# Operands of the third and fourth token block made by GpSimd in units 3 to 13, kept in DRAM and loaded at the change of token group

## The chip, the cores and the metric

The kernel runs on one core of one Trainium2 chip. The metric is the device time of one execution in microseconds, the median of several. A difference of about 0.2% (2.5 us here) is what such a measurement can tell from no change.

## What is computed

Three stages follow one another; the change lies in the third.

```python
def reference(**kwargs):
    attn_out = _attn_ref(q, k, v, alpha)              # gated linear attention, 4 x 8 heads, 768 steps
    x = attn_out.transpose(0, 2, 1, 3).reshape(3072, 384)
    x = _moe_ref(x=x, ...)                            # each row through the one expert of 8 that scores best
    return _moe2_ref(x=x, ...)                        # every row through all 4 experts

def _moe2_ref(x, domain_probs, w1, w2):
    p = domain_probs / (domain_probs.sum(-1, keepdims=True) + 1e-09)
    out = np.zeros((N, D), dtype=np.float32)
    for e in range(E):                                # N = 3072, D = 384, E = 4, F = 1024
        h = np.maximum(x @ w1[e], 0.0)
        out += p[:, e:e + 1] * (h @ w2[e])
    return out.astype(np.float32)
```

## The kernel before

The third stage computes in float32 by three products of rounded parts: every operand A is split into a high part (a cast) and a low part (A minus the high part), and `three` (L1024) issues hi x hi, hi x lo and lo x hi. Its 3072 rows are two token groups of two blocks of 768 rows; a block is six tiles of 128 rows. The hidden width of an expert is done in two halves. So there are 2 groups x 4 experts x 2 halves x 2 blocks = 32 **units**, u = 0 to 31; an even unit works on the first block of its group, an odd one on the second. Units 0 to 15 are token group 0 (blocks x = 0 and 1), units 16 to 31 are group 1 (blocks x = 2 and 3).

The first matrix product of a unit is a fast scheme for 3 x 3 blocks with 15 smaller products in place of 18. For it the block's rows, turned so that tokens lie along the free dimension (`raw_main` or `raw_spare`), are added up into 15 operands, `x_sums` (13 sums and two raw parts), each 128 x 256, and each is split into `x_hi` and `x_lo`. The weights get 15 operands in the same way (`a_sums`, `a_hi`, `a_lo`), once for two units. In a unit TensorE runs the 15 products (`product`, L1029, six matmuls each) and between them the six tiles of the second matrix product of the unit before (`second`, L1047, twelve matmuls each). Its order is written out by hand in `unit` (L1089): products 5, 1, 11, 7, then tile 0 of `second`, products 2 and 8, tile 1, and so on, with six such slots.

Each engine is a queue worked in order, and counters (semaphores) tie them. ScalarE copies product results out of PSUM (`n_kept`, L1425, is the first copy of a unit and marks its start in the trace), rounds the weight operands to `a_hi` (L1384) and makes `act_hi`. VectorE combines results (L2030 to L2064) and adds the second products to `acc` (L2010). GpSimd, called POOL in the rows, makes in an even unit `quad_lo` (L778) and the 12 weight sums (L698), and in an odd unit the 15 `a_lo` (L727). SyncE, called SP, issues the DMAs: weights `w1q` and `w_in`, the rows of the next group into a ring of three tiles, and the output. ScalarE's `a_hi` of an odd unit wait until the weight sums are all made (`a_summed`), and stand in its queue ahead of the copy `r_second` (L1433), which TensorE needs for its third group of products.

At the change of token group the operands of blocks 2 and 3 have to stand where those of blocks 0 and 1 stood, because two sets are all that SBUF holds. The 12 row tiles of group 1 are turned by TensorE, block 2's six in unit 13 and block 3's six in unit 16, three transposes (L1021) a tile, and copied out by ScalarE (L1337). VectorE makes the sums of block 2 from the end of unit 14 on, ScalarE casts them and GpSimd makes the low parts in unit 15; block 3 is made in units 16 and 17 (`x_work` on ScalarE, L1352, and on VectorE, L1964; `x_rests` on GpSimd, L781). `POOL_LOWS` says how many of a block's low parts are GpSimd's; the others are VectorE's (L1961). The sums may not be written before the last product of the block that used the place, which is the `product_done` wait at L1345, L1920 and L1932.

Of the kernel before, what the change touches and what calls it, by code (L numbers as in the profile page):

```python
# [32 lines left out]
P = 128  # L33
# [32 lines left out]
POOL_LOWS = [8, 7, 15, 7]  # L66


def build(nc, qka, gated, first, v, emb_t, emb, tau, w1a, w2a, probs, w1b, w2b, out):
    ctx = ExitStack()  # L70
    with ctx:
# [8 lines left out]
        y_dram = nc.dram_tensor("y_rows", (TOKENS + SLOTS, MODEL), F32).ap()  # L80

# [130 lines left out]
        r_third = sb(late, "r_third", [P, 2 * THIRD])  # L212
        ring = sb(late, "ring", [P, 3, MODEL])
        raw_main = sb(late, "raw_main", [P, KT, BLK])
# [119 lines left out]
        x_low_last = sem("x_low_last")  # L334
        product_done = sem("product_done")
# [127 lines left out]
        def _(sp):  # L463
# [125 lines left out]
            for i in range(3):  # L589
                load_ring(i)  # L590
            for q in range(2, SETS):
                quad_first(q)
                if q == 8:
                    for i in range(SUBS, SUBS + 3):
                        load_ring(i)
                if q == 9:
                    for i in range(SUBS + 3, GT):
                        load_ring(i)
                quad_second(q)
                if q == 7:  # L600
                    for i in range(3, SUBS):
                        load_ring(i)
# [18 lines left out]
        def _(pool):  # L621
# [166 lines left out]

            x_rests(0, 0, POOL_LOWS[0])
            for u in range(UNITS):  # L790
                q, _, _, _, b = unit_of(u)
                if b == 0:
# [10 lines left out]
                    if u == UNITS // 2:  # L803
                        x_rests(3, 0, 5)
                elif u == UNITS // 2 - 1:
                    a_rests(q + 1, 0, 6)
                    x_rests(2, 0, 4)
                    a_rests(q + 1, 6, 9)
                    x_rests(2, 4, 9)
                    a_rests(q + 1, 9, 12)  # L810
                    x_rests(2, 9, 12)
                    a_rests(q + 1, 12, OPS)
                    x_rests(2, 12, POOL_LOWS[2])
                elif u == UNITS // 2 + 1:
                    x_rests(3, 5, POOL_LOWS[3])
                    a_rests(q + 1, 0, OPS)
                elif q + 1 < SETS:
                    a_rests(q + 1, 0, OPS)


        @block.tensor
        def _(pe):
# [206 lines left out]
            def product(u, o, i, first=False):  # L1029
# [5 lines left out]
                if e == 0 and j == 0:  # L1035
                    x = g * BLOCKS + b
                    if at < POOL_LOWS[x]:
                        pe.wait_ge(x_low_first, lows_before(x)[0] + at + 1)
                    else:
                        pe.wait_ge(x_low_last, lows_before(x)[1] + at - POOL_LOWS[x] + 1)  # L1040
# [23 lines left out]
            def between(u, i):  # L1064

                before, after = ring_tiles(u, i)
                if before is not None:
                    pe.wait_ge(dy_used, SUBS * (u - 1) + i)
                    turn_tile(d_y[(i + 1) % 2], ring[:, before % 3, :], ring_loaded[before % 3], before // 3 + 1)
# [6 lines left out]
                if after is not None:  # L1076
                    if before is None:
                        pe.wait_ge(dy_used, SUBS * (u - 1) + i)
                    else:
                        pe.wait_ge(raw_copied, GT + before + 1)  # L1080
                    turn_tile(d_y[(i + 1) % 2], ring[:, after % 3, :], ring_loaded[after % 3], after // 3 + 1)

            def turned(u, i):

                _, after = ring_tiles(u, i)
                if after is not None:
                    pe.wait_ge(raw_copied, GT + after + 1)
# [67 lines left out]
        def _(act):  # L1155
# [184 lines left out]
            def x_highs(x, begin, end):  # L1340

                if begin == 0:
                    act.wait_ge(raw_copied, SUBS * (x + 1))
                    if x >= 2:
                        act.wait_ge(product_done, OPS * (UNITS // 2 - 3 + x))  # L1345
# [6 lines left out]
            def x_work(u, slot):  # L1352

                if u in (0, UNITS // 2):
                    x = 1 if u == 0 else 3
                    if slot == 4:
                        x_highs(x, 0, 3)
                    elif slot == 5:
                        x_highs(x, 3, 5)
                elif u in (1, UNITS // 2 + 1):  # L1360
                    x = 1 if u == 1 else 3
                    if slot == 0:
                        x_highs(x, 5, 7)
                    elif slot == 1:
                        x_highs(x, 7, 12)
                    elif slot == 2:
                        x_highs(x, 12, OPS)
                elif u == UNITS // 2 - 1:
                    if slot == 2:
                        x_highs(2, 0, 4)  # L1370
                    elif slot == 3:
                        x_highs(2, 4, 9)
                    elif slot == 4:
                        x_highs(2, 9, OPS)
# [27 lines left out]
            def kept_tile(u, i):  # L1402
# [4 lines left out]
                before, after = ring_tiles(u, i)  # L1407
                if before is not None:
# [722 lines left out]
```

## Time and profile before

| | |
|---|---|
| median of 3 runs | 1254.66 us (1254.06 to 1254.67) |
| the profiled execution, its time | 1255.4 us |
| its span, first to last instruction | 1253.6 us |
| TensorE busy | 1172.8 us, 94% |
| VectorE, ScalarE, GpSimd busy | 713.4, 548.2, 553.6 us |
| TensorE's share of the chain that ended last | 81% |
| units 0 to 31, first and last `n_kept` | 454.4 to 1215.6 us |

The profiled execution's time is 1.8 us more than its span. TensorE's busy time counts waiting inside its pipeline too, so the place of a loss is better read from the distance of the units' first copies and from the list of waits than from the share.

### The profile page before, as it was taken

The page shows a single profiled execution, that of the slowest core. Times are in us where ns is not written, and L with a number is a line of the kernel's source. Part 1 is how long each engine was busy: PE and PEld are TensorE (multiplying, and loading weights), DVE is VectorE, ACT ScalarE, POOL GpSimd, SP SyncE. Part 2 cuts the span into 40 slices and gives each one's busy share as a digit, 9 for nine tenths or more (in the row PEclk, how much of TensorE's full clock was granted, in tenths as well). Part 3 has the DMA queues.
Part 4 walks back from the last instruction along what each step waited for, and adds up shares of the span by engine and source line. Part 5 has one row for each costly group of instructions (what it writes and reads, how often), then busy time and mean ns, then how long its engine had stood idle before and what let it go on. Part 6 is the DMA issues. An engine that isn't in the chain of part 4 may idle for free.

```text
span 1253.6 us, 23474 instructions
## 1 busy us (share of the span) xinstructions
PE 1172.8 (94%) x8563; PEld 1125.3 (90%) x8564; DVE 713.4 (57%) x1165; ACT 548.2 (44%) x1140; POOL 553.6 (44%) x649
## 2 busy tenths in 40 slices
PE   7999579999999766899999999997799999999999
PEld 7788569999999766899999999997799999999998
DVE  7999644443334174555555655586555655656654
ACT  5677425455355243443444344453434434434431
POOL 4476213354322135455455445386343743653610
PEclk9999889999999977999999999999899999999999
DMA  6786412443442120211010011113010010010002
GB/s 240 263 277 228 158 62 84 158 165 104 144 138 95 59 93 1 70 46 32 26 51 26 26 51 39 52 64 103 4 51 26 26 51 26 26 51 26 27 1 76
DMA packets 54844, 101.85 MB, mean 81 GB/s; under 512 B 7696, under 2 KB 33296, under 8 KB 54752
## 3 DMA queue, kind: packets, MB, share of 16 engines
q1 hardware_dynamic: 47776, 85.07, 20.7%
q0 software_dynamic: 3520, 10.82, 2.6%
q10 hardware_dynamic: 3456, 4.72, 1.0%
q8 instruction: 59, 0.97, 0.3%
q14 instruction: 33, 0.27, 0.1%
HBM read 85.85 MB, written 14.75 MB: 80 GB/s over the span
## 4 chain that ended last, share of the span: by engine, by line
PE 81%; DVE 4%; ACT 4%; issue 3%; POOL 2%; DMA 1%; ACTq 0%; SPq 0%; DVEq 0%; POOLq 0%
PE bank L1025 19%; PE bank L1027 19%; PE bank L1026 19%; PE bank L947 3%; PE bank L949 3%; PE bank L959 3%; PE bank L948 3%; PE bank L960 3%; PE bank L961 3%; PE bank L970 2%; PE bank L849 1%; DVE x_sums L1915 1%; POOL a_sums L698 1%; PE bank L934 1%; DMA acc<-y_rows 1%
## 5 line engine op out<-in xcount | busy, mean ns | idle before, releaser
L1025 PE MATMUL bank<-x_hi,a_hi 128*128 128x256 f32 x960 | 277.3, 289 | 37.4 <-POOL x_lo L770 18.3
L1027 PE MATMUL bank<-x_hi,a_lo 128*128 128x256 f32 x960 | 275.6, 287 | 0.0
L1026 PE MATMUL bank<-x_lo,a_hi 128*128 128x256 f32 x960 | 275.3, 287 | 0.0
L1025 PE MATMUL bank<-quad_hi,act_hi 128*128 128x384 f32 x768 | 259.9, 338 | 0.0
L1026 PE MATMUL bank<-quad_lo,act_hi 128*128 128x384 f32 x768 | 258.7, 337 | 0.0
L1027 PE MATMUL bank<-quad_hi,act_lo 128*128 128x384 f32 x768 | 258.5, 337 | 0.0
L1025 PEld LDWEIGHTS bank<-x_hi,a_hi 128*128 128x128 f32 x960 | 186.4, 194 | 42.3 <-issue 34.6
L727 POOL TENSOR_TENSOR a_lo<-a_sums,a_hi 128x256 fp32r<-128x256 f32 x176 | 130.1, 755 | 162.2 <-ACT a_hi L1384 161.3
L2010 DVE SCALAR_TENSOR_TENSOR acc<-bank,pw,acc 128x384 f32<-128x384 f32 x168 | 103.6, 617 | 158.9 <-PE bank L1027 158.8
L1027 PEld LDWEIGHTS bank<-x_hi,a_lo 128*128 128x128 f32 x960 | 187.6, 195 | 0.0
L1026 PEld LDWEIGHTS bank<-x_lo,a_hi 128*128 128x128 f32 x960 | 187.0, 195 | 0.0
L1400 ACT ACTIVATE act_hi<-bank 128x512 fp32r<-128x512 f32 x160 | 95.5, 599 | 161.4 <-PE bank L1027 153.6
L1025 PEld LDWEIGHTS bank<-quad_hi,act_hi 128*128 128x128 f32 x768 | 146.6, 191 | 0.1
L1026 PEld LDWEIGHTS bank<-quad_lo,act_hi 128*128 128x128 f32 x768 | 146.5, 191 | 0.0
L1027 PEld LDWEIGHTS bank<-quad_hi,act_lo 128*128 128x128 f32 x768 | 145.4, 189 | 0.0
L778 POOL TENSOR_TENSOR quad_lo<-w_in,quad_hi 128x768 fp32r<-128x768 f32 x32 | 58.5, 1847 | 193.0 <-ACT quad_hi L1393 193.0
L2022 DVE SCALAR_TENSOR_TENSOR act_lo<-bank,act_hi 128x512 fp32r<-128x512 f32 x160 | 110.1, 689 | 26.8 <-ACT act_hi L1400 25.2
L682 POOL DMA_INDIRECT y_rows<-cum,scatter_all x27 | 26.8, 992 | 165.8 <-ACT cum L1266 165.8
L959 PE MATMUL bank<-w_hi,hid_hi 128*128 128x384 f32 x216 | 75.1, 348 | 1.9 <-DVE hid_lo L1852 1.9
L960 PE MATMUL bank<-w_lo,hid_hi 128*128 128x384 f32 x216 | 72.9, 338 | 0.0
L961 PE MATMUL bank<-w_hi,hid_lo 128*128 128x384 f32 x216 | 72.9, 337 | 0.0
L698 POOL TENSOR_TENSOR a_sums<-a_sums,w1q 128x256 f32<-128x256 f32 x96 | 71.5, 757 | 1.3
(238 smaller groups left out, 2084.0 us busy)
## 6 DMA issues: line engine op xcount, KB each, us to landing
inputs<-qka SPq DMA_DIRECT2D x24, 512.0 KB, 4.5
w1q<-w1b SPq DMA_DIRECT2D x16, 768.0 KB, 4.5
w_in<-w2b SPq DMA_DIRECT2D x16, 768.0 KB, 4.5
w_raw<-w1a SPq DMA_DIRECT2D x7, 1536.0 KB, 7.1
w_raw<-w2a SPq DMA_DIRECT2D x7, 1536.0 KB, 7.0
inputs<-gated SPq DMA_DIRECT2D x24, 256.5 KB, 3.0
vin<-v SPq DMA_DIRECT2D x24, 256.0 KB, 4.4
x_rows<-x_sb ACTq DMA_DIRECT2D x24, 192.0 KB, 2.7
```

What stands on the lines that cost most here:

```text
L698: pool.tensor_tensor(o, x, y, how).then_inc(a_summed, 1)
L727: pool.tensor_tensor(a_op(a_lo, at), a_full(ORDER[at]), a_op(a_hi, at).bitcast(F32), ALU.subtract).then_inc(a_low, 1)
L778: pool.tensor_tensor(quad_lo[q % 2][:, cols], w2_in[q % 2][:, cols], quad_hi[q % 2][:, cols].bitcast(F32), ALU.subtract).then_inc(quad_low, 1)
L959: pe.matmul(t_y[:, 0:MODEL], hid_hi[:, f, :], w2_hi[:, f, :], start=(f == 0), stop=False)
L960: pe.matmul(t_y[:, 0:MODEL], hid_hi[:, f, :], w2_lo[:, f, :], start=False, stop=False)
L961: last = pe.matmul(t_y[:, 0:MODEL], hid_lo[:, f, :], w2_hi[:, f, :], start=False, stop=(f == FT - 1))
L1025: pe.matmul(o, hi, x_hi, start=first, stop=False, skip_group_check=True)
L1026: pe.matmul(o, hi, x_lo, start=False, stop=False, skip_group_check=True)
L1027: return pe.matmul(o, lo, x_hi, start=False, stop=True, skip_group_check=True)
L1400: act.activation(act_part(act_hi, (3 * u + o) % SLOTS_ACT, r), both(source), ACT.Relu).then_inc(act_high, 1)
L2010: dve.scalar_tensor_tensor(out=row, in0=y, scalar=weight, in1=row, op0=ALU.mult, op1=ALU.add).then_inc(dy_used, 1)
L2022: dve.scalar_tensor_tensor(out=act_part(act_lo, slot, r), in0=both(source), scalar=0.0, in1=act_part(act_hi, slot, r).bitcast(F32), op0=AL ...
```

## The change

The operands of blocks 2 and 3 are no longer made on VectorE, ScalarE and GpSimd at the change of group. GpSimd makes all of them, 30 in number, in units 3 to 13: `stage_op(k)` forms one sum in a piece of the ring's memory (`stage_sum`), casts it into the high half of one of two `stage` buffers and subtracts for the low half. Counter `staged` goes up by one for each. SP stores each pair to a DRAM array `x_ops` (`keep_ops`), and GpSimd waits for the store of operand k-2 before it casts operand k. `STAGE_AT` says up to which k is done after the ordinary GpSimd work of a unit, and `STAGED` in which order. In units 14 and 15 GpSimd issues twelve DMAs (`load_ops`, six a block, 640 KB each) that bring the operands to `x_hi` and `x_lo`, a third of a block at a time, as soon as the products that used the place are done; TensorE waits for them in units 16 and 17 (`ops_loaded`).

For this the row tiles of group 1 are turned earlier: block 2's in unit 2 and block 3's in unit 8 (`ring_tile`). The ring's memory serves the sums from unit 3 on, so the load of the seventh tile (`load_ring(6)`) waits until the 15 operands of block 2 are staged, and ScalarE's first copy of block 3's tiles waits for the same.

```diff
-POOL_LOWS = [8, 7, 15, 7]
+POOL_LOWS = [8, 7]
+STAGED = (5, 11, 4, 8, 13, 14, 3, 10, 7, 12, 2, 9, 6, 1, 15)
+STAGE_AT = {3: 4, 4: 6, 5: 10, 6: 12, 7: 15, 8: 15, 9: 19, 10: 21, 11: 25, 12: 27, 13: 30}
+THREAD = OPS // 3
...
+        x_ops = nc.dram_tensor("x_ops", (BLOCKS, 2, P, OPS * THIRD), F32).ap()
...
+        stage = sb(late, "stage", [P, 2, 2, THIRD], F32R)
         ring = sb(late, "ring", [P, 3, MODEL])
+        stage_sum = ring[:, :, :].rearrange("p n d -> p (n d)")[:, 0:4 * THIRD].rearrange("p (n t) -> p n t", t=THIRD)
...
-        def ring_tiles(u, i):
-            if u == UNITS // 2 - 3:
-                return None, i
-            if u == UNITS // 2 and i < 3:
-                return SUBS + 2 * i, SUBS + 2 * i + 1
-            return None, None
+        def ring_tile(u, i):
+            return {2: i, UNITS // 4: SUBS + i}.get(u)
...
                 if i >= 3:
                     sp.wait_ge(rows_turned, GT + i - 2)
+                if i == SUBS:
+                    sp.wait_ge(staged, OPS)
                 sp.dma_start(ring[:, i % 3:i % 3 + 1, :], rows(GT + i, 1)).then_inc(ring_loaded[i % 3], 16)
...
+            def keep_ops(begin, end):
+                for k in range(begin, end):
+                    x, i = k // OPS, ORDER.index(STAGED[k % OPS])
+                    sp.wait_ge(staged, k + 1)
+                    sp.dma_start(x_ops[x, :, :, i * THIRD:(i + 1) * THIRD].rearrange("h p t -> p h t"),
+                                 stage[:, k % 2, :, :].bitcast(F32)).then_inc(op_stored[k % 2], 16)
+            kept_ops = 0
             for q in range(2, SETS):
                 quad_first(q)
+                upto = STAGE_AT.get(2 * q - 2, kept_ops + 1) - (0 if q == 8 else 1)
...
+                if q <= 8:
+                    keep_ops(kept_ops, max(upto, kept_ops))
+                    kept_ops = max(upto, kept_ops)
+                if q == 2:
+                    for i in range(3, SUBS):
+                        load_ring(i)
+                if q == 5:
+                    for i in range(SUBS, GT):
+                        load_ring(i)
                 quad_second(q)
+                if q <= 7:
+                    upto = STAGE_AT[2 * q - 1] - 1
+                    keep_ops(kept_ops, max(upto, kept_ops))
+                    kept_ops = max(upto, kept_ops)
...
+            def stage_op(k):
+                x, i = 2 + k // OPS, STAGED[k % OPS]
+                a, b, c, d = (stage_sum[:, n, :] for n in range(4))
+                def make(o, m, n, how):
+                    pool.wait_ge(stage_order, piece.now())
+                    pool.tensor_tensor(o, m, n, how).then_inc(stage_order, piece.one())
...
+                elif i == 6:
+                    make(a, b_in(x, 0, 1), b_in(x, 0, 2), ALU.add)
+                    make(a, a, b_in(x, 1, 1), ALU.add)
+                    pool.wait_ge(stage_order, piece.now())
+                    pool.tensor_scalar(a, a, -1.0, None, ALU.mult).then_inc(stage_order, piece.one())
+                else:
+                    source = b_in(x, *B_RAW[i])
+                if k >= 2:
+                    pool.wait_ge(op_stored[k % 2], 16 * (k // 2))
+                pool.wait_ge(stage_order, piece.now())
+                pool.tensor_copy(stage[:, k % 2, 0, :], source).then_inc(stage_order, piece.one())
+                pool.wait_ge(stage_order, piece.now())
+                pool.tensor_tensor(stage[:, k % 2, 1, :], source, stage[:, k % 2, 0, :].bitcast(F32),
+                                   ALU.subtract).then_inc(staged, 1)
+            def load_ops(x, part):
+                pool.wait_ge(product_done, OPS * (UNITS // 2 - BLOCKS + x) + THREAD * (part + 1))
+                span, cols = (slice(part * n, (part + 1) * n) for n in (THREAD, THREAD * THIRD))
+                for h, place in ((0, x_hi[x]), (1, x_lo[x])):
+                    pool.dma_start(place[:, span, :], x_ops[x, h, :, cols].bitcast(F32R).rearrange("p (n t) -> p n t", t=THIRD)
+                                   ).then_inc(ops_loaded[3 * x + part], 16)
...
                             a_part(q + 1, part)
-                    if u == UNITS // 2:
-                        x_rests(3, 0, 5)
+                            if u == UNITS // 2 - 2 and part % 2 == 1:
+                                if part == 1:
+                                    for i in range(2):
+                                        pool.wait_ge(op_stored[i], 16 * OPS)
+                                load_ops(0, part // 2)
                 elif u == UNITS // 2 - 1:
...
+                    for part in range(3):
+                        a_rests(q + 1, THREAD * part, THREAD * (part + 1))
+                        load_ops(1, part)
...
+                for k in range(STAGE_AT.get(u - 1, 0), STAGE_AT.get(u, 0)):
+                    stage_op(k)
...
+                if e == 0 and j == 0 and g == 1 and at % THREAD == 0:
+                    pe.wait_ge(ops_loaded[3 * b + at // THREAD], 32)
...
+                tile = ring_tile(u, i)
+                if tile is not None:
+                    pe.wait_ge(dy_used, SUBS * (u - 1) + i)
+                    turn_tile(d_y[(i + 1) % 2], ring[:, tile % 3, :], ring_loaded[tile % 3], tile // 3 + 1)
...
+                tile = ring_tile(u, i)
+                if tile is not None:
+                    if tile == SUBS:
+                        act.wait_ge(staged, OPS)
+                    keep_raw(d_y[(i + 1) % 2], 2 + tile // SUBS, tile % SUBS, GT + tile + 1)
```

On VectorE, ScalarE and GpSimd all `x_work` and `x_rests` for blocks 2 and 3 are gone.

The first place is GpSimd's queue at the end of an odd unit. Before, after the last `a_lo` of unit 7 the next row is `quad_lo` of unit 8:

```order
L727 TENSOR_TENSOR a_lo<-a_sums,a_hi 128x256 [waits a_high] x2
L727 TENSOR_TENSOR a_lo<-w1q,a_hi 128x256 [waits a_high]
L727 TENSOR_TENSOR a_lo<-a_sums,a_hi 128x256 [waits a_high] x3
L778 TENSOR_TENSOR quad_lo<-w_in,quad_hi 128x768 [waits quad_high] x2
L698 TENSOR_TENSOR a_sums<-w1q 128x256 [waits a_low,quad_w1_loaded]
```

Now operands 12, 13 and 14 stand between them in unit 7:

```order
L751 TENSOR_TENSOR a_lo<-w1q,a_hi 128x256 [waits a_high]
L751 TENSOR_TENSOR a_lo<-a_sums,a_hi 128x256 [waits a_high] x3
L822 TENSOR_TENSOR ring<-raw_main 128x256 [waits stage_order,staged]
L822 TENSOR_TENSOR ring<-ring,raw_main 128x256 [waits stage_order]
L859 TENSOR_SCALAR ring<-ring 128x256 [waits stage_order]
L865 CAST stage<-ring 128x256 [waits stage_order,op_stored0]
L867 TENSOR_TENSOR stage<-ring,stage 128x256 [waits stage_order]
L865 CAST stage<-raw_main 128x256 [waits stage_order,op_stored1,staged]
L867 TENSOR_TENSOR stage<-raw_main,stage 128x256 [waits stage_order]
L865 CAST stage<-raw_main 128x256 [waits stage_order,op_stored0,staged]
L867 TENSOR_TENSOR stage<-raw_main,stage 128x256 [waits stage_order]
L802 TENSOR_TENSOR quad_lo<-w_in,quad_hi 128x768 [waits quad_high] x2
```

Nine instructions have come in, and the last cast waits for a store of SP (`op_stored0`).

The second place is SP's queue. Before, from unit 11 on, with the ring loads in units 13 to 16 (in units 3 to 11 it held only `w1q` and `w_in` in turn):

```order
L544 DMA w1q<-w1b 128x3x512 [waits a_low]
L550 DMA w_in<-w2b 128x4x384 [waits dy_ready]
L561 DMA ring<-y_rows 128x384 [waits rows_turned] x3
L544 DMA w1q<-w1b 128x3x512 [waits a_low]
L561 DMA ring<-y_rows 128x384 [waits rows_turned] x3
L550 DMA w_in<-w2b 128x4x384 [waits dy_ready]
L568 DMA out<-acc 128x2x384 [waits dy_used] x3
L544 DMA w1q<-w1b 128x3x512 [waits a_low]
L561 DMA ring<-y_rows 128x384 [waits rows_turned] x3
```

Now, from `w_in` at the end of unit 6 to `w_in` at the end of unit 8:

```order
L556 DMA w_in<-w2b 128x4x384 [waits dy_ready]
L604 DMA x_ops<-stage 128x2x256 [waits staged] x3
L550 DMA w1q<-w1b 128x3x512 [waits a_low]
L569 DMA ring<-y_rows 128x384 [waits staged,rows_turned]
L569 DMA ring<-y_rows 128x384 [waits rows_turned] x5
L556 DMA w_in<-w2b 128x4x384 [waits dy_ready]
```

The six ring loads of the second half have come from the end of unit 13 and of unit 15 to the end of unit 7, behind stores and weights, and the first of them waits for `staged`.

The third place is GpSimd's queue in unit 14, where the weight sums of the next two units are made. Before, the twelve sums stood in one piece, here from the third to the tenth:

```order
L698 TENSOR_TENSOR a_sums<-w1q 128x256
L698 TENSOR_TENSOR a_sums<-a_sums,w1q 128x256 [waits a_summed]
L698 TENSOR_TENSOR a_sums<-w1q 128x256
L698 TENSOR_TENSOR a_sums<-a_sums,w1q 128x256 [waits a_summed]
L698 TENSOR_TENSOR a_sums<-w1q 128x256
L698 TENSOR_TENSOR a_sums<-a_sums,w1q 128x256
L698 TENSOR_TENSOR a_sums<-a_sums,w1q 128x256 [waits a_summed] x2
```

Now, from the third to the eleventh:

```order
L722 TENSOR_TENSOR a_sums<-w1q 128x256
L722 TENSOR_TENSOR a_sums<-a_sums,w1q 128x256 [waits a_summed]
L875 DMA x_hi<-x_ops 128x1280 [waits product_done,op_stored1,op_stored0]
L875 DMA x_lo<-x_ops 128x1280
L722 TENSOR_TENSOR a_sums<-w1q 128x256
L722 TENSOR_TENSOR a_sums<-a_sums,w1q 128x256 [waits a_summed]
L722 TENSOR_TENSOR a_sums<-w1q 128x256
L722 TENSOR_TENSOR a_sums<-a_sums,w1q 128x256
L875 DMA x_hi<-x_ops 128x1280 [waits product_done]
L875 DMA x_lo<-x_ops 128x1280
L722 TENSOR_TENSOR a_sums<-a_sums,w1q 128x256 [waits a_summed] x2
L722 TENSOR_TENSOR a_sums<-w1q 128x256
```

Four DMA issues stand ahead of the last sums.

## Rows read from the trace of the kernel before

**Rows 1.** Stages: busy us (instructions) of PE, PEld, DVE, ACT, POOL; clock, DMA, GB/s

```profile
690.00:720.00 30.00, 30.00 (x212) 30.00 (x211) 18.14 (x28) 11.88 (x23) 12.69 (x16) 1.00 0.09 28
870.00:880.00 10.00, 4.78 (x25) 4.81 (x26) 6.47 (x10) 2.06 (x5) 7.33 (x9) 0.66 0.61 197
880.00:900.00 20.00, 14.62 (x77) 13.87 (x76) 8.71 (x18) 8.12 (x23) 8.35 (x12) 0.83 0.00 0
```

**Rows 2.** First copy of units 13 to 18: start, duration, engine, line, out<-in [idle before]

```profile
771.07 0.59 ACT L1425 COPY n_kept<-bank 128x512 f32<-128x512 f32 x1 [2.19 <-PE bank L1027]
797.27 0.59 ACT L1425 COPY n_kept<-bank 128x512 f32<-128x512 f32 x1 [1.06 <-PE bank L1027]
820.51 0.59 ACT L1425 COPY n_kept<-bank 128x512 f32<-128x512 f32 x1 [2.20 <-PE bank L1027]
843.75 0.59 ACT L1425 COPY n_kept<-bank 128x512 f32<-128x512 f32 x1 [1.61 <-PE bank L1027]
876.88 0.59 ACT L1425 COPY n_kept<-bank 128x512 f32<-128x512 f32 x1 [1.08 <-PE bank L1027]
913.47 0.59 ACT L1425 COPY n_kept<-bank 128x512 f32<-128x512 f32 x1 [1.90 <-PE bank L1027]
```

**Rows 3.** TensorE's waits, 866 to 930 us: total us, times, longest

```profile
PE bank L1025 <- POOL x_lo L770: 8.1, 2, 5.7
PE bank L1025 <- DVE x_lo L1961: 5.6, 4, 1.9
```

**Rows 4.** GpSimd instructions of the staged kinds: timeline, then all of one line, ns

```profile
281.40 0.41 POOL L741 CAST a_hi<-a_sums 128x256 fp32r<-128x256 f32 x1
281.90 0.73 POOL L727 TENSOR_TENSOR a_lo<-a_sums,a_hi 128x256 fp32r<-128x256 f32 x1
...
L727 POOL TENSOR_TENSOR a_lo<-a_sums,a_hi x176: 717/740/1332, 253.1 to 1190.5; 128x256 fp32r<-128x256 f32 x176
```

**Rows 5.** GpSimd timeline, the last `a_lo` of unit 7 and what follows

```profile
653.05 0.73 POOL L727 TENSOR_TENSOR a_lo<-a_sums,a_hi 128x256 fp32r<-128x256 f32 x1 [2.08 <-ACT a_hi L1384]
666.18 3.65 POOL L778 TENSOR_TENSOR quad_lo<-w_in,quad_hi 128x768 fp32r<-128x768 f32 x2 [12.39 <-ACT quad_hi L1393]
```

**Rows 6.** DMA issues: count, KB each, us to landing; whole span

```profile
out<-acc SPq DMA_DIRECT2D x11, 384.0 KB, 2.5
...
out<-acc SPq DMA_DIRECT2D x2, 192.0 KB, 1.9
```

**Rows 7.** The same for 774 to 790 us (ring alone)

```profile
ring<-y_rows SPq DMA_DIRECT2D x3, 192.0 KB, 2.3
```

**Rows 8.** The same for 794 to 806 us (ring issued behind weights)

```profile
w1q<-w1b SPq DMA_DIRECT2D x1, 768.0 KB, 4.7
ring<-y_rows SPq DMA_DIRECT2D x3, 192.0 KB, 4.8
```

**Rows 9.** TensorE timeline, unit 8: first product after tile 0 of `second`

```profile
658.92 0.28 PE L1025 MATMUL bank<-x_hi,a_hi 128*128 128x256 f32 x1
```

**Rows 10.** Stages of 2 us around TensorE's longest wait, columns as in rows 1

```profile
874.00:876.00 2.00, 0.78 (x3) 0.81 (x4) 1.85 (x3) 0.47 (x2) 2.00 (x4) 0.50 1.04 390
876.00:878.00 2.00, 2.00 (x11) 2.00 (x11) 0.00 (x0) 0.59 (x1) 1.33 (x2) 0.50 0.56 204
878.00:880.00 2.00, 2.00 (x14) 2.00 (x14) 0.70 (x1) 0.67 (x2) 0.00 (x0) 0.74 0.00 0
```

**Rows 11.** GpSimd's indirect DMA issues, all of one line, ns min/median/max

```profile
L674 POOL DMA_INDIRECT xg<-x_rows,gather_all x28: 944/984/1513, 159.2 to 406.6; - x28
```

**Rows 12.** Timeline, units 4 and 5: last weight sum, casts, r_second, TensorE's next product

```profile
585.09 0.73 POOL L698 TENSOR_TENSOR a_sums<-w1q,a_sums 128x256 f32<-128x256 f32 x1
...
587.99 0.40 ACT L1384 CAST a_hi<-a_sums 128x256 fp32r<-128x256 f32 x1
590.11 0.59 ACT L1433 COPY r_second<-bank 128x512 f32<-128x512 f32 x1 [1.71 <-PE bank L1027]
...
592.71 0.28 PE L1025 MATMUL bank<-x_hi,a_hi 128*128 128x256 f32 x1
```

More of the change, by code:

```diff
@@ L334, in build @@
         x_low_last = sem("x_low_last")
+        stage_order = sem("stage_order")
+        staged = sem("staged")
+        op_stored = [sem(f"op_stored{i}") for i in range(2)]
+        ops_loaded = [sem(f"ops_loaded{i}") for i in range(BLOCKS * 3)]
         product_done = sem("product_done")
@@ L787, in a_rests @@
                     a_rest(q, at)
+            piece = Tally()
+            def stage_op(k):
[4 more added lines that the diff above has]
+                    pool.tensor_tensor(o, m, n, how).then_inc(stage_order, piece.one())
+                if k % OPS == 0:
+                    pool.wait_ge(raw_copied, SUBS * (x + 1))
+                if k >= 1:
+                    pool.wait_ge(staged, k)
+                source = {5: a, 11: b, 4: b, 8: b, 13: c, 14: b, 3: a, 10: b, 7: d, 12: a, 2: b, 9: d, 6: a}.get(i)
+                if i == 5:
+                    pool.tensor_tensor(a, b_in(x, 0, 2), b_in(x, 0, 0), ALU.subtract).then_inc(stage_order, piece.one())
+                elif i == 11:
+                    pool.tensor_scalar(b, b_in(x, 1, 2), -1.0, None, ALU.mult).then_inc(stage_order, piece.one())
+                elif i == 4:
+                    make(b, a, b_in(x, 2, 1), ALU.subtract)
+                elif i == 8:
+                    make(b, b_in(x, 1, 1), a, ALU.subtract)
+                elif i == 13:
+                    make(c, b_in(x, 2, 0), a, ALU.subtract)
+                elif i == 14:
+                    make(b, b_in(x, 1, 0), a, ALU.subtract)
+                elif i == 3:
+                    make(a, b_in(x, 0, 1), b_in(x, 2, 1), ALU.add)
+                elif i == 10:
+                    make(b, a, b_in(x, 0, 2), ALU.add)
+                elif i == 7:
+                    make(d, b_in(x, 1, 2), b_in(x, 2, 2), ALU.add)
+                    make(d, d, b, ALU.add)
+                elif i == 12:
+                    make(a, c, b_in(x, 2, 2), ALU.subtract)
+                elif i == 2:
+                    make(b, b_in(x, 1, 2), a, ALU.subtract)
+                elif i == 9:
+                    make(d, b_in(x, 1, 0), b_in(x, 1, 1), ALU.subtract)
+                    make(d, d, b, ALU.subtract)
+                elif i == 6:
[12 more added lines that the diff above has]
+                                   ALU.subtract).then_inc(staged, 1)
@@ L1064, in between @@
             def between(u, i):
[L1066 to L1069, printed above, removed]
                 if u >= 1:
@@ L1075, in between @@
                         turn_tile(d_y[tile % 2], acc[:, SUBS + tile, :], rows_loaded[3 + tile // 3], 1)
[L1076 to L1081, printed above, removed]
+                tile = ring_tile(u, i)
+                if tile is not None:
+                    pe.wait_ge(dy_used, SUBS * (u - 1) + i)
+                    turn_tile(d_y[(i + 1) % 2], ring[:, tile % 3, :], ring_loaded[tile % 3], tile // 3 + 1)
             def turned(u, i):
-                _, after = ring_tiles(u, i)
-                if after is not None:
-                    pe.wait_ge(raw_copied, GT + after + 1)
+                tile = ring_tile(u, i)
+                if tile is not None:
+                    pe.wait_ge(raw_copied, GT + tile + 1)
             def unit(u):
```

102 lines of the change are left out of this document (24 added, 78 removed).

## The prediction

> **What bounds the kernel now.** I read the stages first, then the distance of the units, then TensorE's waits, then the queues at the few places that the change touches. In a plain stretch of the third stage TensorE is busy for all of 30 us at full clock while VectorE, ScalarE and GpSimd are busy 18, 12 and 13 us: TensorE is the bound, and whatever makes it wait adds to the end. Between 870 and 900 us it is busy 19.4 us of 30, at a granted clock of 0.66 and 0.83 [rows 1]. The first copies of the units measure what that costs. Unit 14 to 15 and 15 to 16 take 23.24 us each, the plain length. Unit 16 takes 33.13, unit 17 36.59, unit 13 26.20 [rows 2]. The excess is 9.89 + 13.35 = 23.24 us at the change of group and 2.96 in unit 13. In unit 13 only the six turned tiles are extra, so 2.96 is the price of six turns; unit 16 has six too, its excess holds the same 2.96. The rest, 20.3 us, is waiting for `x_lo`, longest 5.7 us, 13.7 in this stretch [rows 3], with half clock and smaller gaps behind it. The chain is: product of unit 15 done, sums on VectorE, cast, low part, product.
>
> **What goes.** With the operands loaded from DRAM, units 16 and 17 have no sums, casts, low parts or turns, and unit 13 no turns. They fall to 23.24 us: 23.24 + 2.96 = 26.20 us are taken away. What becomes late next there? The loads. Block 2's six are issued in unit 14, two each after four, eight and twelve of the weight sums, a whole unit before their use; block 3's in unit 15 after five, ten and fifteen products, the last at its end. A block is 3.9 MB; the rate reached while PE waited is 390 GB/s [rows 10], so 10 us a block, in a unit of 23. The last third (1.3 MB, 3.4 us and a latency of 2.3 as in rows 7) is wanted by the eleventh product of unit 17, over 30 us after its issue. Hidden, with 20 us to spare.
>
> **What comes: the turns.** Six in unit 2 and six in unit 8, one in each slot as in unit 13: 2 x 2.96 = 5.92 us on TensorE. In unit 2 the first three ring loads go out where they did before, behind the last low parts of block 1, so I add no wait.
>
> **What comes: 94 GpSimd instructions (17 sums a block, 30 a block for cast and subtraction).** A cast takes 0.41 us and the instruction that depends on it starts 0.50 after it; a subtraction takes 0.73 to 0.74 [rows 4], so 0.83 with the same 0.09 of its wait. An operand with one sum is 0.83 + 0.50 + 0.83 = 2.16 us. Sign changes (`tensor_scalar`) are not in the trace: between the cast's 0.50 and the sum's 0.83, I take 0.50, one source being read. The fullest odd units, 5 and 11, get four operands with 13 instructions, 3 x 2.16 + 2.99 = 9.5 us. Room: GpSimd stands idle for 12.39 us from the last `a_lo` to `quad_lo` [rows 5]. Hidden. In even units the two operands come after the weight sums and push the `a_lo` back by up to 5.2 us; those are wanted only by the next unit, and GpSimd has gaps of 2 us before them. Behind the stores in SP's queue stands `w1q`, which now goes out 7.3 us later than the last `a_lo` (three operands); with 4.7 us to land [rows 8] it is there 12.0 us after, and GpSimd reads it after `quad_lo`, 12.39 + 3.65 us after [rows 5]. Hidden by 4 us. No staged instruction lies beside VectorE's one SBUF-to-SBUF operation of a unit, which comes near the unit's end, so I count no slowing there; if it met, the worst GpSimd subtraction, 1.33 against 0.74 [rows 4], bounds it.
>
> **What comes: one wait that is not hidden.** TensorE turns the seventh tile in unit 8 after the first tile of `second`, at 658.92 in the time of the trace before [rows 9]. The tile's place in the ring is free only after operand 14. GpSimd ends unit 7's last `a_lo` at 653.78 [rows 5]. Operand 12: two sums, a sign change, cast, subtraction, 0.83 + 0.83 + 0.50 + 0.50 + 0.83 = 3.49, to 657.27. Its store, 256 KB between rows of 192 and 384 KB, takes 1.9 to 2.5 [rows 6], I take 2.2: landed at 659.5. Operand 13, a raw part, 1.33, to 658.6. Operand 14 may cast only when that store has landed: 659.6 + 1.33 = 660.9. SP then issues the ring load. Alone it lands in 2.3 [rows 7], at 663.2; but 768 KB of `w1q` go out just ahead, at about 659.1, land at 663.8, and a ring tile behind such a load lands with it or just after, 4.8 against 4.7 [rows 8]: 664.0. TensorE stands from 658.92 to 664.0, **5.1 us**. Behind it in its queue is all of unit 8, and ScalarE waits with it. From below: with the store hidden and no `w1q` ahead the tile is there at 662.2, 3.3 us; from above: nine instructions at 1.33 each [rows 4] end at 665.8, and 4.8 behind a load gives 670.6, 11.7 us.
>
> The clock adds to it. After the 5.7 us wait of before [rows 3] the clock was 0.50 when work resumed at 875.22, and it was 0.74 on the mean of 878 to 880, so at the lower level (1.2 GHz) until 879.04 [rows 10]: 3.82 us at half speed lose **1.9 us**. I take the same here; nothing if the wait stays short, twice that if a second drop follows, as the 0.83 of 880 to 900 shows can be [rows 1].
>
> **What comes: twelve DMA issues on GpSimd.** Four stand ahead of the last weight sums in unit 14. A plain issue is not in the trace; an indirect one takes 0.98 us, at most 1.51 [rows 11]. From below nothing, from above 1.51. I take 0.98: the sums are ready 3.9 us later. In the plain pair of units they are ready at 585.82, four casts take 1.3 us and `r_second` 0.59, and TensorE wants that at 592.71 [rows 12]: room of 592.71 - 585.82 - 1.3 - 0.6 = 5.0 us. 3.9 fits with 1.1 to spare; four at 1.51 are 6.0, a wait of 1.0 and perhaps 1.9 of clock.
>
> **Sum.** 26.20 - 5.92 - 5.1 - 1.9 = 13.3 us less. The profiled execution took 1255.4, so 1242.1 by itself; it lay 0.74 above the median, which gives 1254.66 - 13.3 = **1241.4 us**. With the bounds of the wait in unit 8 (3.3 and no clock loss, 11.7 and 3.8) its own range is 1237.7 to 1249.9.
>
> **Rivals.** First, no wait in unit 8: if the sums or the ring go faster than I reckon, or if TensorE comes later to the seventh tile. For it speaks only that it is a matter of 5 us; against it that GpSimd cannot begin before 653.78 and needs 9 dependent instructions and a DMA, with TensorE there 5.1 us after the start. It gives 1254.66 - 20.28 = 1234.4.
>
> Second, the DMA issues on GpSimd take longer than the indirect ones. Then `a_sums` come late in unit 15, ScalarE's queue stops at its first `a_hi`, and `r_second` behind it. The point is 5.0 / 4 = 1.25 us an issue; at 1.51, the longest row, 1.0 + 1.9 more, 1244.3; at 2.5 us 5.0 + 1.9, 1248.3. For it: four issues stand in one piece of serial work. Against it: the median of 28 rows is 0.98. The Trainium skill (SBUF — State Buffer, section "SBUF: two separate sides") says that GpSimd writes the descriptors of its own DMAs through ports that it shares with VectorE, is shut out while a VectorE operation in a two-port mode runs, and gives 0.62 us alone against 3.1 beside such a copy. No run here shows a plain issue; by 3.1 us four issues would be 7.4 us too late, 1254.66 - 13.3 + 7.4 + 1.9 = 1250.7 as an estimate.
>
> Third, part of the gain at the change of group stays away, because the loads crowd the weights and the output, or something else is late there: if one of the two units keeps its excess without turns (6.9 or 13.35, mean 10), about 1251.
>
> Fourth, on the other side: slower. Every staged instruction takes 1.5 us or more, by waits for stores and for its own results. From the 12.39 us and the 5.0 us of room, 13 instructions make TensorE wait from 17.4 / 13 = 1.34 us each. At 1.5 units 5 and 11 lose 2.1 each, 3 and 9 (12 instructions) 0.6 each, and unit 8 waits 9 x (1.5 - 0.68) = 7.4 longer: 12.8, with the clock of two or three such waits 1.9 each, 17.5: 1258.9. Only the largest row, 1.33, comes near it.
>
> **Chances.** Forecast 0.62, no wait 0.10, slow issues 0.13, gain kept back 0.09, slower 0.06. Faster by over 0.2% (2.5 us, about what a measurement of this kernel can tell from no change) 0.91, within 0.2% 0.04, slower 0.05. The range from 1234 to 1250 leaves out the slower case and the far parts of the second and third.
>
> **What would show it.** Units 16, 17 and 13 at 23.24 us; units 2 and 8 at 26.2 and about 33; one TensorE wait of 4 to 7 us on the ring load in unit 8, with 1.2 GHz behind it; units 3 to 7 and 9 to 14 unchanged; GpSimd's `a_sums` ready before ScalarE needs them in unit 15. I am wrong if the waits turn up in the staged units, if units 16 or 17 stay long, or if unit 8 has no wait.

## The result, and the profile after

| | median us | lowest to highest | runs |
|---|---|---|---|
| before | 1254.66 | 1253.52 to 1254.89 | 5 |
| after | 1243.36 | 1239.68 to 1245.28 | 5 |

The ratio is 0.9908 [0.9887, 0.993]: 11.3 us faster, 2.0 us above the predicted 1241.4 and inside the range. The profiled execution took 1239.68 us, with a span of 1237.5. One execution of the kernel before, of the 14 beside two of the variants below, was a slow one of 4009.76 us and is left out.

The third stage is read first, as before. These are first copies of units in the kernel after (ScalarE's timeline; columns as in [rows 2]): units 2, 3, 8, 9, 13, 14, 16, 17 and 18.

```profile
512.03 0.59 ACT L1492 COPY n_kept<-bank 128x512 f32<-128x512 f32 x1 [1.29 <-PE bank L1113]
538.23 0.59 ACT L1492 COPY n_kept<-bank 128x512 f32<-128x512 f32 x1 [1.07 <-PE bank L1113]
...
654.43 0.59 ACT L1492 COPY n_kept<-bank 128x512 f32<-128x512 f32 x1 [1.90 <-PE bank L1113]
688.21 0.59 ACT L1492 COPY n_kept<-bank 128x512 f32<-128x512 f32 x1 [1.07 <-PE bank L1113]
...
781.17 0.59 ACT L1492 COPY n_kept<-bank 128x512 f32<-128x512 f32 x1 [2.19 <-PE bank L1113]
804.41 0.59 ACT L1492 COPY n_kept<-bank 128x512 f32<-128x512 f32 x1 [1.90 <-PE bank L1113]
...
850.89 0.59 ACT L1492 COPY n_kept<-bank 128x512 f32<-128x512 f32 x1 [1.90 <-PE bank L1113]
874.13 0.59 ACT L1492 COPY n_kept<-bank 128x512 f32<-128x512 f32 x1 [2.19 <-PE bank L1113]
897.37 0.59 ACT L1492 COPY n_kept<-bank 128x512 f32<-128x512 f32 x1 [1.90 <-PE bank L1113]
```

Units 16 and 17 take 23.24 us each, where [rows 2] had 33.13 and 36.59. Unit 13, from 781.17, takes 23.24 too (before 26.20), and unit 2 takes 26.20 (before 23.24). Unit 8 takes 33.78. Between unit 2 and unit 18 lie 385.34 us; in the kernel before they were 398.04. The 12.70 us between them are 9.89 + 13.35 + 2.96 taken away, 2.96 added in unit 2, and 10.54 added in unit 8.

The busy time of unit 16 in the kernel after has the columns of [rows 1], where the stages from 870 to 900 us are the end of unit 16 and most of unit 17 of the kernel before.

```profile
850.89:874.13 23.24, 23.24 (x164) 23.24 (x163) 13.14 (x20) 8.02 (x13) 11.85 (x14) 1.00 0.33 109
```

In unit 16, and in unit 17 as well, TensorE is busy for all of 23.24 us at full clock, where from 870 to 880 us it had been busy half of the time at a clock of 0.66. What it still waits for from 500 us to the end (us in total, times, longest), besides 1.1 us in two waits for `raw_main` at the turns:

```profile
PE bank L1107 <- DMA ring<-y_rows: 6.1, 1, 6.1
PE bank L1111 <- DVE x_lo L2024: 3.2, 2, 1.7
```

The waits for `x_lo` of [rows 3] at the change of group are gone; the 3.2 us left lie in unit 1. The one new wait is that for the ring load in unit 8. Its history is on GpSimd's timeline, from the last `a_lo` of unit 7 through operands 12, 13 and 14:

```profile
652.61 0.73 POOL L751 TENSOR_TENSOR a_lo<-a_sums,a_hi 128x256 fp32r<-128x256 f32 x1 [2.07 <-ACT a_hi L1454]
...
654.94 0.85 POOL L859 TENSOR_SCALAR ring<-ring 128x256 f32<-128x256 f32 x1
655.92 0.40 POOL L865 CAST stage<-ring 128x256 fp32r<-128x256 f32 x1
...
659.42 0.40 POOL L865 CAST stage<-raw_main 128x256 fp32r<-128x256 f32 x1 [0.99 <-POOL stage L867]
659.89 0.72 POOL L867 TENSOR_TENSOR stage<-raw_main,stage 128x256 fp32r<-128x256 f32 x1
```

Then SyncE's queue, which sends the stores of operands 12 and 13, `w1q` and, once operand 14 is done, the ring loads; and TensorE's turn:

```profile
657.17 1.64 SPq L604 DMA_DIRECT2D x_ops<-stage  x2
658.85 0.47 SPq L550 DMA_DIRECT2D w1q<-w1b  x1
660.69 10.04 SPq L569 DMA_DIRECT2D ring<-y_rows  x5
```

```profile
664.69 0.87 PE L1107 MATMUL bank<-ident,ring 128*128 128x128 f32 x3 [6.05 <-DMA ring<-y_rows]
```

The 6.05 in brackets is TensorE standing still, from 658.64 to 664.69, 4.0 us after the load was issued at 660.69. The cast of operand 14 begins 2.25 us after the store of operand 12 was sent (659.42 - 657.17), for which GpSimd stands idle for 0.99 us; the row names GpSimd's own instruction, which had long been done. The clock in stretches of 2 us around it (us, PE busy, granted clock, DMA share, GB/s):

```profile
660.00:662.00 2.00, 0.00 (x0) 0.70 0.88 261
662.00:664.00 2.00, 0.00 (x0) 0.50 1.03 343
664.00:666.00 2.00, 1.31 (x6) 0.50 0.29 108
666.00:668.00 2.00, 2.00 (x12) 0.59 0.38 98
```

The clock falls to its lower level (1.2 GHz) while TensorE stands, and comes back at about 667.6 (0.59 is 1.64 us at half and 0.36 at full). TensorE works at half speed for 2.9 us of this and loses 1.5. So unit 8 is 23.24 + 2.96 (turns) + 6.05 + 1.53.

### The profile page after: what moved, and what is told of

It is laid out like the page before. It is cut to its first block, busy times and chain, and to the rows that moved or that the text cites. A ratio compares the mean times of both kernels' runs of the same rounds, so it can differ in the third digit from the quotient of the medians.

```text
span 1237.5 us, 23533 instructions
## 1 busy us (share of the span) xinstructions
PE 1167.0 (94%) x8563; PEld 1120.7 (91%) x8564; DVE 696.4 (56%) x1125; ACT 539.5 (44%) x1110; POOL 600.9 (49%) x733
## 4 chain that ended last, share of the span: by engine, by line
PE 82%; DVE 4%; ACT 3%; issue 3%; DMA 2%; POOL 1%; ACTq 0%; SPq 0%; POOLq 0%; DVEq 0%
PE bank L1111 20%; PE bank L1112 19%; PE bank L1113 19%; PE bank L1033 3%; PE bank L1045 3%; PE bank L1035 3%; PE bank L1047 3%; PE bank L1046 3%; PE bank L1034 3%; PE bank L1056 2%; DVE x_sums L1982 1%; PE bank L935 1%; PE bank L1020 1%; PE bank L1107 1%; DMA acc<-y_rows 0%
```

## The experiments

Two questions were open: what the wait in unit 8 hangs on, and how near to waiting the staged work and the DMA issues on GpSimd bring the other units. Beside them stood a third: the five times after differ by 5.6 us, those before by 1.4. (That is not a trait of the kernel after alone: 13 executions of the kernel before, beside two of the variants, lie between 1252.29 and 1257.88 us, 5.6 us apart.)

**The changed kernel again.** No edit.

> The changed kernel once more, unchanged, on the chip that also runs the two variants beside it. It is the yardstick for them, and it asks where the spread of its five times (1239.68 to 1245.28) is born. Theory A (the spread is made where TensorE waits for the ring load in unit 8: the half-clock stretch behind it is longer in some executions): the profile shows everything up to unit 8 and from unit 9 to 18 as before, and unit 8 between 33.8 and some 38 us; a variant without that wait has a spread of 1.5 us or less. Theory B (the spread is made ahead of unit 2, where the profiled run of the changed kernel was already 3.4 us ahead of the kernel before): unit 2 starts between 512 and 516 us, unit 8 lasts 33.8 us in every profile, and a variant without the wait spreads as far. Median expected by both: 1243.

Measured: 1243.41 us (1241.89 to 1244.46), ratio 0.9916 [0.9903, 0.993]. Units 3 to 7 and 9 to 30 take 23.23 to 23.25 us each, unit 8 34.02. Theory B, as far as two profiles can show it: this profiled execution has a span 3.8 us longer than the one above, and 3.6 of these lie ahead of unit 2, which starts at 515.66 here. The table behind the experiments gives that start for every profile.

**Ring loads ahead of `w1q`.** The edit:

```
                 if q == 5:
-                    for i in range(SUBS, GT):
+                    for i in range(SUBS + 3, GT):
                         load_ring(i)
...
+                if q == 4:
+                    for i in range(SUBS, SUBS + 3):
+                        load_ring(i)
```

> One thing is moved: SyncE issues the three ring loads of unit 8 ahead of the 768 KB load w1q instead of behind it. Theory 1 (TensorE's wait of 6.05 us in unit 8 is the arrival of the ring rows: GpSimd's last operand of the block, which frees their place, at 660.69, and a load that takes 3.9 us behind w1q where one alone takes 2.3): the load lands some 1.6 us earlier, near 663.0, TensorE waits about 4.5 us, unit 8 lasts about 32.2 us, the time falls by 1.6 us. Theory 2 (the load's landing is set by the store of the last operand beside it, and w1q costs it nothing): unit 8 stays at 33.8 us and the time does not move. Against both: w1q, now the later one by 1.8 us, is late for its own reader; then the wait in unit 8 keeps its end and only changes its name.

Measured: 1241.98 us (1239.72 to 1242.84), ratio 0.9905 [0.9892, 0.9919]. The time does not tell it from the kernel after; the profile does. SyncE's queue and TensorE's turn:

```profile
661.45 1.28 SPq L569 DMA_DIRECT2D ring<-y_rows  x3
662.77 0.43 SPq L550 DMA_DIRECT2D w1q<-w1b  x1
```

```profile
663.97 0.87 PE L1110 MATMUL bank<-ident,ring 128*128 128x128 f32 x3 [4.57 <-DMA ring<-y_rows]
```

The turn begins 2.5 us after the issue instead of 4.0, and the wait is 4.57 us instead of 6.05: theory 1. But unit 8 lasts 33.06, only 0.7 us less. What the wait lost, the clock took back:

```profile
660.00:662.00 2.00, 0.00 (x0) 0.92 0.39 131
662.00:664.00 2.00, 0.03 (x1) 0.50 0.73 212
664.00:666.00 2.00, 2.00 (x10) 0.50 0.73 211
666.00:668.00 2.00, 2.00 (x10) 0.50 0.91 334
668.00:670.00 2.00, 2.00 (x12) 0.87 0.12 38
```

The low stretch lasts to about 668.5, and TensorE, at work from 663.97, runs through 4.5 us of it at half speed: 2.3 us lost, where the longer wait lost 1.5. `w1q` was not late for its reader: no unit behind unit 8 lasts longer than 23.24 us.

**Operands earlier, ring loads ahead of `w1q`.** The edit is the one above and

```
-STAGE_AT = {3: 4, 4: 6, 5: 10, 6: 12, 7: 15, 8: 15, ...
+STAGE_AT = {3: 4, 4: 7, 5: 11, 6: 15, 7: 15, 8: 15, ...
```

> The operands of the third token block are made one unit earlier at the end: the table that says how many are done by the end of each unit is 4, 7, 11, 15, 15 for units 3 to 7 where it was 4, 6, 10, 12, 15, so that the three of unit 7 are spread over units 4 to 6 and GpSimd has none left in unit 7; the ring loads stand ahead of w1q. Theory 1 (the wait in unit 8 comes from the three operands that GpSimd still makes behind the sums of unit 7): no wait for the ring in unit 8, which lasts 26.2 us (23.24 and the turn of 2.96) where it lasted 33.78, and the time falls by 7.6 us to about 1235.8. Rival (the cover in units 4 to 6 is not enough for three or four operands a unit, 13 instructions of 0.74 us or 9.6 us at most in one unit): quad_lo and a_sums of units 5 to 7 come late, TensorE waits in one or two of these units 1 to 4 us each, and the time falls by 2 to 6 us only. If the spread of the changed kernel is made by the wait, it falls here to 1.5 us or less.

Measured: 1235.31 us (1232.94 to 1239.12), ratio 0.9855 [0.9837, 0.9874]; 8.1 us below the kernel after on the same chip. Unit 8 lasts 26.19, units 3 to 7 23.23 to 23.25. TensorE's waits from 500 us on, besides those for `raw_main`, all lie in unit 1:

```profile
PE bank L1114 <- DVE x_lo L2027: 4.8, 3, 1.7
```

Theory 1: the 7.6 us of unit 8 come from the three operands that stood behind the sums of unit 7. The rival falls: one operand more in unit 4 and two more in unit 6 make nothing wait. The spread of its times, 6.2 us, is as wide as that of the kernel after, so the wait in unit 8 does not make it.

**The earlier table alone.**

> The earlier table alone (4, 7, 11, 15, 15 for units 3 to 7); the ring loads stay behind w1q. It splits the gain of the variant that had both edits. Reading 1 (GpSimd's last operand set the end of the wait, the order on SyncE's queue only 0.7 to 1.6 us of it): SyncE issues w1q at the end of unit 7 and the ring load 0.4 us behind it, near 657.0 on the time scale of the variant with both edits; it lands 3.9 to 4.8 us later, 660.9 to 661.8, and TensorE gets to the turn at 661.7, so that it waits 0.1 us or not at all, unit 8 lasts 26.2 us and the time is that of the variant with both edits, 1235.3 within its spread. Reading 2 (w1q delays the ring load by more when both are issued together): TensorE waits 1 to 3 us, runs 1 to 2 us longer at half clock, unit 8 lasts 28 to 31 us, and the time is 1237.5 to 1240.

Measured: 1235.46 us (1233.69 to 1236.46), ratio 0.9845 [0.9832, 0.9859], the same as with both edits. SyncE's queue and TensorE's turn:

```profile
657.12 0.37 SPq L550 DMA_DIRECT2D w1q<-w1b  x1
657.59 14.26 SPq L569 DMA_DIRECT2D ring<-y_rows  x6
```

```profile
662.58 0.52 PE L1107 MATMUL bank<-ident,ring 128*128 128x128 f32 x3 [0.19 <-DMA ring<-y_rows]
```

The ring load, directly behind `w1q`, is used 5.0 us after its issue (662.58 - 657.59), and TensorE waits for 0.19. Reading 1: the table does it, and the order on the queue is worth nothing once the operands are early, though there is no room left either.

**Operands heaped.** Nine operands stand in unit 5 and nine in unit 11:

```
-STAGE_AT = {3: 4, 4: 6, 5: 10, 6: 12, 7: 15, 8: 15, 9: 19, 10: 21, 11: 25, 12: 27, 13: 30}
+STAGE_AT = {3: 4, 4: 4, 5: 13, 6: 13, 7: 15, 8: 15, 9: 19, 10: 19, 11: 28, 12: 28, 13: 30}
```

> The same operands, but heaped: the table says 4, 4, 13, 13, 15 for units 3 to 7 and 15, 19, 19, 28, 28, 30 for units 8 to 13, so that nine operands (some 31 instructions of 0.74 us or less, about 22 us) stand in unit 5 and nine again in unit 11, and two in unit 7. Theory 1 (GpSimd's staged work is free only as far as its idle time of a unit goes, about 15 us): quad_lo and the sums a_sums behind it come about 10 us late in the unit after each heap, 5.0 us of that are covered, TensorE waits about 5 us and runs some 1.7 us longer at half clock, in units 6 or 7 and again in 12 or 13: +13 us; unit 8 loses most of its wait, with two operands left in unit 7 instead of three (-1 to -6): about 1250 us. Rival (the instructions of GpSimd are not what the next unit waits for, since quad_lo has a whole set of slack): no wait in units 5 to 13, unit 8 at 28 to 33 us, the time 1238 to 1243, as the unchanged kernel or better.

Measured: 1252.92 us (1249.44 to 1254.53), ratio 0.9983 [0.9972, 0.9994]. Units 7 and 13 last 29.96 us each, 6.72 too long, unit 8 30.48. GpSimd, from the first heaped instruction to `quad_lo` behind the last, then ScalarE and TensorE in unit 7:

```profile
611.53 0.74 POOL L822 TENSOR_TENSOR ring<-raw_main,ring 128x256 f32<-128x256 f32 x1
...
634.61 3.65 POOL L802 TENSOR_TENSOR quad_lo<-w_in,quad_hi 128x768 fp32r<-128x768 f32 x2
```

```profile
646.67 0.71 ACT L1454 CAST a_hi<-a_sums 128x256 fp32r<-128x256 f32 x2 [8.75 <-POOL a_sums L722]
```

```profile
648.53 0.39 PE L1111 MATMUL bank<-x_hi,a_hi 128*128 128x256 f32 x1 [4.34 <-ACT r_second L1500]
```

Theory 1. The heap takes 23.1 us, GpSimd's idle 12.39 of [rows 5] are used up, `quad_lo` and the weight sums behind it slip, ScalarE's first cast waits 8.75 us for them, `r_second` stands behind it in ScalarE's queue, and TensorE waits 4.34 us for `r_second`. So the cast can slip by 4.4 us (8.75 - 4.34) before TensorE notices. The unit loses 2.38 us more. The clock in stretches of 2 us:

```profile
648.00:650.00 2.00, 1.47 (x9) 0.83 0.00 0
650.00:652.00 2.00, 2.00 (x11) 0.50 0.00 0
652.00:654.00 2.00, 2.00 (x11) 0.82 0.00 0
```

That is 0.7 + 2.0 + 0.7 us at half, 1.7 lost. Another 0.34 is a wait for `quad_lo`, without which `second` may not begin. It ends at 638.26 (634.61 + 3.65), and TensorE, which has stood for 0.34 us, goes on 0.1 us later; its row names no releaser:

```profile
638.36 0.41 PE L1111 MATMUL bank<-quad_hi,act_hi 128*128 128x384 f32 x1 [0.34 <-issue]
```

The last 0.3 us of the unit is not settled.

**Loads cut in four.** 48 issues in units 14 and 15 instead of 12, with the same bytes. (The expectation names units 8 and 9 as well; all the loads are in 14 and 15.)

```
-                    pool.dma_start(place[:, span, :], x_ops[x, h, :, cols]...
+                    for j in range(4):
+                        rows = slice(j * P // 4, (j + 1) * P // 4)
+                        pool.dma_start(place[rows, span, :], x_ops[x, h, rows, cols]...
...
-                    pe.wait_ge(ops_loaded[3 * b + at // THREAD], 32)
+                    pe.wait_ge(ops_loaded[3 * b + at // THREAD], 128)
```

> Each of the twelve loads of stored operands is cut into four along the partitions: 48 issues on GpSimd's queue in units 14, 15 (and their like in the third block's change, units 8 and 9) instead of 12; bytes, order and waits stay. Theory 1 (the issues delay the sums a_sums that stand behind them on GpSimd, with room of about 5 us before TensorE notices): 16 issues of 0.55 us instead of 4 ahead of the last sums make them 6.6 us later; ScalarE's a_hi, which waited 0.52 us in unit 15, waits some 7 us, TensorE waits 2 to 4 us with up to 1.7 us of half clock behind it, at the one or two changes of group: +3 to +8 us. Theory 2 (an issue costs by its bytes or descriptors: a quarter of the rows takes a quarter of 0.55 us): the sums do not move, the time stays. Theory 3 (an issue on GpSimd costs 1 us or more where many stand in a row, as the prediction feared): a_hi waits over 15 us, TensorE over 10 us, +15 us or more.

Measured: 1247.22 us (1246.1 to 1249.14), ratio 0.9937 [0.9914, 0.996]. Unit 15 lasts 27.37 us, 4.13 too long, all other units as after. The issues that stand ahead of the last weight sums in unit 14, first the four of the kernel after, then the first eight of the sixteen of this one (the other eight take 2.00 and 1.99):

```profile
822.23 0.65 POOL L875 DMA_DIRECT2D x_hi<-x_ops  x1
822.88 0.58 POOL L875 DMA_DIRECT2D x_lo<-x_ops  x1
...
826.23 0.56 POOL L875 DMA_DIRECT2D x_hi<-x_ops  x1
826.78 0.55 POOL L875 DMA_DIRECT2D x_lo<-x_ops  x1
```

```profile
826.18 2.15 POOL L877 DMA_DIRECT2D x_hi<-x_ops  x4
828.28 1.99 POOL L877 DMA_DIRECT2D x_lo<-x_ops  x4
```

All issues of the line, ns (min/median/max), of the kernel after and of this one:

```profile
L875 POOL DMA_DIRECT2D x_hi<-x_ops x6: 559/559/651, 822.2 to 849.7; - x6
L875 POOL DMA_DIRECT2D x_lo<-x_ops x6: 541/541/576, 822.9 to 850.3; - x6
```

```profile
L877 POOL DMA_DIRECT2D x_hi<-x_ops x24: 507/514/633, 826.2 to 863.3; - x24
L877 POOL DMA_DIRECT2D x_lo<-x_ops x24: 517/530/547, 828.3 to 865.2; - x24
```

An issue costs nearly as much at a quarter of the rows as at all of them, so theory 2 falls, and theory 3 with it. ScalarE's first cast in unit 15, in the kernel after and in this one, and TensorE's wait in this one:

```profile
830.20 0.72 ACT L1454 CAST a_hi<-a_sums 128x256 fp32r<-128x256 f32 x2 [0.52 <-POOL a_sums L722]
```

```profile
839.80 0.71 ACT L1457 CAST a_hi<-a_sums 128x256 fp32r<-128x256 f32 x2 [6.18 <-POOL a_sums L722]
```

```profile
841.65 0.39 PE L1114 MATMUL bank<-x_hi,a_hi 128*128 128x256 f32 x1 [2.33 <-ACT r_second L1503]
```

Theory 1: 5.8 us more of issues (8.13 against 2.34) make the cast 5.7 us later, and the rest of the span (next table) is 4.3 to 4.5 us longer than in the two profiles of the kernel after, within the 3 to 8 expected. From these rows TensorE should begin to wait where the issues ahead of the sums pass 8.13 - 2.33 = 5.8 us, an estimate; the kernel after uses 2.34 of them.

**All profiles side by side.** The start of unit 2 is its first copy; the rest is the span less that.

| kernel | unit 2 starts | unit 8 lasts | rest of the span |
|---|---|---|---|
| before | 515.43 | 23.24 | 738.2 |
| after | 512.03 | 33.78 | 725.5 |
| after, again | 515.66 | 34.02 | 725.6 |
| ring loads first | 512.79 | 33.06 | 724.7 |
| operands earlier, ring loads first | 515.27 | 26.19 | 717.8 |
| operands earlier | 515.77 | 26.56 | 718.2 |
| operands heaped | 516.73 | 30.48 | 735.7 |
| loads cut in four | 515.67 | 34.08 | 729.9 |

The two executions of the kernel after differ by 0.2 us in the rest and by 3.6 ahead of unit 2, where the change does nothing. So the rest of the span tells a change in this stage to some tenths of a microsecond, the medians to some 2 us. What makes the stages ahead of unit 2 vary was not tried. The stretch from 150 to 200 us is one place: TensorE is busy there for 39.75 us at a clock of 0.84 in the kernel after, and for 37.64 us at 0.80 in its second profile.

## Why the prediction was right

It stood at 13.3 us less from five terms. The profile gives 12.7, each from the step that was named for it.

- **What goes, 26.20 us:** 26.20 measured. Units 13, 16 and 17 fall to 23.24. The loads are hidden as reckoned, although they do crowd the rest: from 825 to 880 us the weights `w1q` and `w_in` take 8.1 and 7.7 us to land instead of 4.6 and 4.7 in the whole span (4.6 and 5.2 at the change of group in the kernel before). Nobody waits for them, so the third rival does not happen.
- **The turns, 5.92 us:** 5.92 measured, 2.96 each in units 2 and 8.
- **The ring load in unit 8, 5.1 us:** 6.05, the one term that was mis-sized beyond a few tenths. The chain is the one named, the wait for the store of operand 12 included (2.25 us, 2.2 reckoned). The sign change starts its successor after 0.98 us, not 0.50; with shorter steps elsewhere the last operand is done 0.2 us later than reckoned. The rest is the ring load behind `w1q`, for which 3.1 us from its issue were taken and 4.0 passed. The assumption that such a load lands together with the one ahead came from [rows 8], where the two were issued 0.4 us apart; here they were 1.8 us apart, and the ring rows were used 1.1 us after `w1q` had landed (658.85 + 4.7 = 663.6, against 664.69). The variant with the ring loads first measures this step alone: 2.5 us instead of 4.0. The prediction gives two times for `w1q`, 7.3 us after the last `a_lo` in its paragraph on the instructions and 5.3 (659.1) in this one; 5.5 was measured, and nothing hung on it.
- **The clock behind it, 1.9 us:** 1.5. The row of [rows 10] was a good guide to the level and a poor one to the length. The runs show what was missing: the loss depends on how much of the low stretch falls into the wait itself. The clock was low from about 660.8 to 667.6 here and from 661.7 to 668.5 with the ring loads first, 6.8 us in both. TensorE came back 3.9 us into it here and lost 1.5, and 2.3 us into it there and lost 2.3. That this term came out 0.4 too large beside a wait 0.95 too small is chance; it brought the sum nearer.
- **The DMA issues on GpSimd, hidden:** they are, with more room than reckoned: 0.54 to 0.65 us an issue where 0.98 was taken, and a room of 5.8 us where 5.0 was. The second rival would have begun at 5.8 / 4 = 1.45 us an issue. By the Trainium skill (SBUF — State Buffer, section "SBUF: two separate sides") a DMA of GpSimd's takes 3.1 us beside a VectorE copy from SBUF to SBUF. No run here shows that: none of the 60 issues of the two kernels exceeds 0.651 us, and VectorE ran no copy at all while they were issued, so the case was not put to the test. What did meet them in unit 14 is `act_lo<-r_third,act_hi`, VectorE's one operation of a unit with both inputs in SBUF:

```profile
823.45 3.90 DVE L2069 SCALAR_TENSOR_TENSOR act_lo<-r_third,act_hi 128x512 fp32r<-128x512 f32 x1
```

  It began with a weight sum of GpSimd and ended 0.02 us after the second pair of issues, 3.90 us where it took 0.78 in unit 14 of the kernel before. GpSimd's own instructions kept their times (0.56 and 0.55 us for these issues), and unit 14 its 23.24 us. The prediction asked only what VectorE might do to GpSimd; here it was VectorE that took longer.
- **The staged instructions, hidden:** 0.40 to 0.87 us each, far below the 1.34 from which the fourth rival decides. The heaped variant shows that the room has an end: its 31 instructions, 0.75 us each on the mean, are more than GpSimd's idle time of a unit holds and cost 6.7 us in each of two units.
- **No wait in unit 8,** the first rival, did not happen with this table. It does with the earlier one, at 1235.3 and 1235.5; the rival's price was 1234.4.

The median fell by 11.3 us, not by 12.7. In the second set of runs it fell by 10.45 (1253.86 to 1243.41). 0.4 us of what is missing lie outside the span: the time is 1.7 to 1.8 us more than the span in every run of the kernel before and 2.2 to 2.3 more in every run of the kernel after; why is open. The other 1 to 1.7 us are of the size by which the start of unit 2 moves between profiles; that they arise there is likely from the table, but the timed runs beside the profiles do not show it.

The kernel could have gained 19.5 us with the same instructions: the variant with the earlier table alone (1235.46 against 1254.99) differs from it in three numbers.

## What to carry to other kernels

When work moves to an engine that is idle, place it by the last point at which something else is queued behind it, not by the share of idle time: three operands at the end of unit 7 cost 7.6 us, the same three earlier nothing. Where TensorE will wait anyway, a shorter wait may give back only half of what it was shortened by (1.48 us less wait gave 0.7 here), since TensorE then works through more of the low clock; taking the wait away gives all. In a kernel whose first stages vary from run to run, compare the distances of like points behind them.

## What the runs showed of the hardware that was not expected

- A GpSimd operation with one source and a constant (`tensor_scalar`, 128x256) took 0.85 to 0.87 us, more than the one with two tensors (0.74), and the dependent cast started 0.98 us after its start. In the heaped variant it took 1.17 us both times (632.12 and 785.52) that it ran beside VectorE's `act_lo<-r_third,act_hi`.
- The cost of a plain DMA issue on GpSimd hardly depends on its rows: 0.51 and 0.53 us on the median for 32, 0.56 and 0.54 for 128.
- A ring load of 192 KB was used 2.5 us after its issue with no weights ahead, 4.0 behind a 768 KB load sent 1.8 us earlier, and 5.0 behind one sent 0.5 us earlier.
- VectorE's `act_lo<-r_third,act_hi` (128x512, both inputs in SBUF) took 3.90 us in unit 14 beside four weight sums and two DMA issues of GpSimd, in the kernel after and in its second profile, and 0.69 to 0.85 us in most units.
